# Reordering the hand-over from attention to the first MoE steps: value sums, weight splits and snapshots in other places of the engines' programs

**Profiler page.** One profiled execution on the slowest core, in us unless ns is written; L12 is line 12 of the kernel. 1 busy time (PEld: TensorE's weight loads), 2 busy tenths in 40 slices (PEclk: granted clock), 3 DMA queues, 4 the chain that ended last, 5 costly groups with the idle time before them and its releaser, 6 DMA issues.

```text
span 835.6 us, 13851 instructions
## 1 busy us (share of the span) xinstructions
PE 814.5 (97%) x5014; PEld 800.9 (96%) x5014; DVE 537.9 (64%) x1194; ACT 399.3 (48%) x859; POOL 556.5 (67%) x414
## 2 busy tenths in 40 slices
PE   5889999999999999999999999999999999999998
PEld 4688999999999999999999999999999999999998
DVE  6888656666655665665665665665665666666665
ACT  3865454444454454433434344444555554554541
POOL 3688655656655799566566588787488787466450
PEclk9989999999999999999999999999999999999999
DMA  9945233142211122122122121121122122321102
GB/s 281 281 126 189 90 117 106 51 153 74 97 52 70 51 84 89 51 76 95 51 82 90 51 88 65 51 93 59 51 74 79 50 82 72 126 86 67 51 1 76
DMA packets 26420, 74.72 MB, mean 89 GB/s; under 512 B 14704, under 2 KB 15856, under 8 KB 20208
## 3 DMA queue, kind: packets, MB, share of 16 engines
q1 hardware_dynamic: 26352, 73.84, 26.9%
HBM read 70.66 MB, written 3.17 MB: 88 GB/s over the span
## 4 chain that ended last, share of the span: by engine, by line
PE 90%; POOL 3%; ACT 3%; issue 2%; DVE 2%; DMA 1%; SPq 0%; DVEq 0%; ACTq 0%; POOLq 0%
PE bank L1155 29%; PE bank L1157 29%; PE bank L1156 29%; ACT prob L676 1%; PE bank L1110 1%; PE bank L1147 1%; PE bank L1121 1%; DMA v_cols<-v_t 1%; POOL wu_lo L536 1%; POOL wd_lo L548 1%; DVE masked L889 0%; POOL xb_other_lo L572 0%; DVE v_sum L877 0%; POOL wd_lo L564 0%; ACT xb_first_hi L737 0%
## 5 line engine op out<-in xcount | busy, mean ns | idle before, releaser
L957 DVE TENSOR_TENSOR xa<-bank,xa 128x384 f32<-128x384 f32 x352 | 195.8, 557 | 219.9 <-PE bank L1157 215.5
L1155 PE MATMUL bank<-h_hi,wd_hi 128*128 128x384 f32 x768 | 257.3, 335 | 0.3 <-DVE xa L955 0.2
L1157 PE MATMUL bank<-h_lo,wd_hi 128*128 128x384 f32 x768 | 256.7, 334 | 0.0
L1156 PE MATMUL bank<-h_hi,wd_lo 128*128 128x384 f32 x768 | 256.6, 334 | 0.0
L548 POOL TENSOR_TENSOR wd_lo<-stage,wd_hi 128x1024 fp32r<-128x1024 f32 x47 | 113.1, 2406 | 165.5 <-ACT wd_hi L719 165.5
L760 ACT ACTIVATE h_hi<-bank 128x384 fp32r<-128x384 f32 x192 | 94.5, 492 | 230.6 <-DVE bank L990 183.3
L1155 PEld LDWEIGHTS bank<-h_hi,wd_hi 128*128 128x128 f32 x768 | 144.2, 188 | 2.4 <-issue 1.5
L1156 PEld LDWEIGHTS bank<-h_hi,wd_lo 128*128 128x128 f32 x768 | 144.2, 188 | 0.0
L1157 PEld LDWEIGHTS bank<-h_lo,wd_hi 128*128 128x128 f32 x768 | 144.2, 188 | 0.0
L536 POOL TENSOR_TENSOR wu_lo<-stage,wu_hi 128x1024 fp32r<-128x1024 f32 x47 | 113.9, 2424 | 0.2 <-ACT wu_hi L707 0.2
L1155 PE MATMUL bank<-xb_other_hi,wu_hi 128*128 128x384 f32 x336 | 112.3, 334 | 0.3 <-ACT snap L744 0.3
(11 more groups left out here) (79 smaller groups left out, 1271.3 us busy)
## 6 DMA issues: line engine op xcount, KB each, us to landing
stage<-weights SPq DMA_DIRECT2D x48, 1024.0 KB, 4.9
k_win<-k_w SPq DMA_DIRECT2D x8, 720.0 KB, 7.7
v_win<-v_w SPq DMA_DIRECT2D x8, 576.0 KB, 8.7
q_bd<-q_t SPq DMA_DIRECT2D x16, 192.0 KB, 8.2
p_bc<-p_rows SPq DMA_DIRECT2D x8, 384.0 KB, 4.8
v_cols<-v_t SPq DMA_DIRECT2D x6, 384.0 KB, 5.9
out<-xa SPq DMA_DIRECT2D x4, 384.0 KB, 7.6
out<-xa SPq DMA_DIRECT2D x8, 192.0 KB, 1.9
```

What stands on the lines that cost most here:

```text
L957: nc.vector.tensor_tensor(at, y_bank(g, t), at, ALU.add).then_inc(y_taken, 1)
L1155: nc.tensor.matmul(dst, w_h, a_h, start=first, stop=False, skip_group_check=True)
L1156: nc.tensor.matmul(dst, w_l, a_h, start=False, stop=False, skip_group_check=True)
L1157: return nc.tensor.matmul(dst, w_h, a_l, start=False, stop=last, skip_group_check=True)
```

**Timings so far.**

| what | value |
|---|---|
| median of three runs | 837.34 us (836.52 to 837.48) |
| the profiled execution's own time | 837.34 us |
| its span in the trace | 835.6 us |
| TensorE busy | 814.5 us, 97% |
| VectorE / ScalarE / GpSimd busy | 537.9 / 399.3 / 556.5 us |
| granted TensorE clock, 36 to 48 us | 0.89 |
| granted TensorE clock, 48 to 52 us | 0.50 |
| granted TensorE clock, 56 us on | 1.00 |

**Reference program.**

```python
# attention: (2, 8, 768, 64), blocks of 32, window 16
k_sum = k.reshape(B, H, nb, block, D).max(axis=3)
v_sum = v.reshape(B, H, nb, block, D).mean(axis=3)
scores_l = where(|i - j| < 16, scale * q @ k.T, -1e9)
scores_s = scale * q @ k_sum.T + log(block)
a = softmax(concatenate([scores_l, scores_s], -1))
attn = a @ concatenate([v, v_sum], axis=2)
# x = attn as (1536 tokens, 512)
p = domain_probs / (domain_probs.sum(-1, keepdims=True) + 1e-9)
moe = sum over 4 experts e of p[:, e:e+1] * (maximum(x @ w1[e], 0) @ w2[e])    # 512 -> 1024 -> 512
h = moe @ w_in                                                             # 512 -> 2048
out = (h * sigmoid(1.702 * h)) @ w_out                                     # 2048 -> 512
```

**Patch.** It moves calls within the programs of five engines and their slots; no call is added or removed, and no size changes.

- The sums over value blocks (VectorE), their turning (TensorE) and their means (ScalarE) are made one slot earlier for units 1 to 3. GpSimd's spreading of them stays in its slots.
- The split of the downward weights of step 0 moves: on ScalarE from slot 14 to slot 13, on GpSimd from step 0 to slots 14 and 15.
- In step 1, ScalarE's program goes from `keep(1,1)`, `exponent(12)`, `high_hidden(1,"C11")`, `high_moved(0,5)`, `high_raw(2)` to `exponent(12)`, `high_raw(2)`, `high_hidden(1,"C11")`, `keep(1,1)`, `high_moved(0,5)`.
- In step 1, VectorE's program has `low_moved(4)` after `take_y(0,0)`, `low_hidden(1,"C11")` ahead of `take_y(0,1)`, and `value_sums(4)` after `take_y(0,3)`.

```diff
--- before.py
+++ after.py
@@ -260,11 +260,6 @@
         def turned(g):
 
             return [KT] if g == 1 else unit_after(g, 1)
-
-        def values_due(slot, lag):
-
-
-            return [u for u in range(KT) if slot - lag == GROUPS * u + L_SUM + (u > 0)]
 
         def keys_due(slot):
 
@@ -600,13 +595,16 @@
                     normalize(k)
                 for u in keys_due(slot):
                     spread_key_maxima(u)
-                for u in values_due(slot, 2):
+                for u in unit_starting(slot, L_MEAN + 1):
+                    if u == 0:
+                        spread_value_means(u, kwin_done, 2)
+                for u in unit_starting(slot, L_MEAN + 2):
                     if u:
                         spread_value_means(u, norm_done, slot - L_NORM + 1)
-                    else:
-                        spread_value_means(u, kwin_done, 2)
                 if slot in (11, 12):
                     low_first(slot - 11)
+                if slot in (14, 15):
+                    low_first(slot - 12)
 
             for g in range(STEPS):
                 ph, part = preparing(g)
@@ -657,9 +655,6 @@
                     low_moved(ph, 1)
                 if part == 4:
                     low_moved(ph, 5)
-                if g == 0:
-                    low_first(2)
-                    low_first(3)
                 if g + 1 < STEPS:
                     low_down(g + 1)
                 for u in unit_after(g, 1):
@@ -767,7 +762,7 @@
                 for k in group(slot, L_TRANS):
                     if on_act(k):
                         copy_prob_t(k)
-                for u in values_due(slot, 1):
+                for u in unit_starting(slot, L_MEAN):
                     value_means(u)
                 if slot == 10:
                     high_raw(0)
@@ -775,7 +770,6 @@
                     high_moved(0, 0)
                 if slot == 13:
                     high_moved(0, B12)
-                if slot == 14:
                     high_down(0, 0)
                     high_down(0, 1)
                 if slot == 16:
@@ -796,26 +790,23 @@
                 soon = ph == 1
                 keep(g, 0)
                 if g == 1:
-
                     high_moved(0, 4)
                     high_down(1, 0)
                     high_down(1, 1)
-                    keep(1, 1)
                     exponent(B_GROUPS)
-                    high_hidden(1, "C11")
+                if more:
+                    high_raw(g + 1)
+                if ffn:
+                    sigmoid(g, "C11")
+                high_hidden(g, "C11")
+                for k in step_group(g):
+                    if g > 1:
+                        exponent(k)
+                for k in step_group(g - 1):
+                    take_x(k)
+                keep(g, 1)
+                if g == 1:
                     high_moved(0, 5)
-                    high_raw(2)
-                else:
-                    if more:
-                        high_raw(g + 1)
-                    if ffn:
-                        sigmoid(g, "C11")
-                    high_hidden(g, "C11")
-                    for k in step_group(g):
-                        exponent(k)
-                    for k in step_group(g - 1):
-                        take_x(k)
-                    keep(g, 1)
                 if more:
                     high_sums(g + 1)
                 if part == 0:
@@ -1015,7 +1006,7 @@
                         copy_prob_t(k)
                 for u in keys_due(slot):
                     key_maxima(u)
-                for u in values_due(slot, 0):
+                for u in unit_starting(slot, L_SUM):
                     value_sums(u)
                 if slot == 1:
                     normalize_weights()
@@ -1041,7 +1032,6 @@
             sum_first(3)
             low_moved(3)
             sum_first(4)
-            low_moved(4)
 
             for g in range(1, STEPS):
                 if g == 1:
@@ -1050,13 +1040,14 @@
                     mask_scores(B_GROUPS)
                     gate(1, "C11")
                     take_y(0, 0)
-                    value_sums(KT)
+                    low_moved(4)
+                    low_hidden(1, "C11")
                     take_y(0, 1)
-                    low_hidden(1, "C11")
                     invert_sums(B_GROUPS)
                     take_y(0, 2)
                     low_moved(5)
                     take_y(0, 3)
+                    value_sums(KT)
                 else:
                     take_y(g - 1, 0)
                     low_hidden(g - 1, "C12")
```

**Estimate beforehand.** From step 1 on TensorE's matmuls were taken to bound the kernel, so a hole there stays in the time. The sum was 837.3 + 4.0 (late P4) - 0.8 (attention stage) + 0.5 (clock) = 841.0 us, range 838.9 to 843.2.

**Effect.** Change in run time: +0.96%.

The changed kernel takes 845.61 us (844.2 to 846.78, four runs) against 837.41 us (836.52 to 838.55, four runs of the kernel before); the ratio is 1.0096, 95% interval 1.0077 to 1.0116. It is 8.2 us slower. The profiled execution took 845.02 us, with a span of 843.2 us. The diff moves calls in the programs of four engines, GpSimd, ScalarE, VectorE and TensorE, not of five.

The account below looks back on a forecast made before the run.

Parts of the forecast that it names:

- The rival: Follow-up runs' rival: attention-stage slots cause the loss; hardly any of the 8.2 us returns with ScalarE's order back; no chance given.
- The hole ahead of P7: Step 1, TensorE: snapshot after P6 stands behind the next weights' split, so P7 starts about 4.7 us late.
- the chain feeding GpSimd's second weight sum: Step 1, GpSimd: claimed untouched, so the second weight sum stays at 68.02 to 68.75 us and the split starts after it.
- The wait for the value sum: Step 1: value sum follows the fourth y tile; TensorE's turn waits until about 75.9 us, P4 starts near 78.8.
- The clock: TensorE: the hole may bring back the 0.50 clock, under a half likely, for 1 to 2 us; +0.5 in the sum.
- The attention stage: Moved value sums: ScalarE's exponentials come 0.9 us earlier once, for other units the delay only changes place; -0.8 us.
- P4 late by 4.0 in the forecast: Step 1, TensorE: P4 starts near 78.8 us instead of 74.84, +4.0 us, absorbing the old 1.4 us wait for normalized scores.

**Why the prediction was right on the side and wrong on the size.**

The forecast was 841.0 us, within 838.9 to 843.2, and 85 in 100 for slower; the kernel took 845.61 us against 837.41, so it lost 8.2 us where 3.7 were forecast.

**The main cause.** In step 1 the changed programs of ScalarE and VectorE leave TensorE, which bounds the kernel from there on, without work. The product P7 can't start before ScalarE has taken the snapshot of the bank after P6; ScalarE now takes it behind the split of the next weights, and that split waits for GpSimd's weight sums; VectorE makes the low part of the fourth sum, which P7 reads, and the value sum, which TensorE turns ahead of P4, later than before. With both orders put back and all else as changed the kernel took 838.45 us against 838.19 for the one before (ratio 1.0008, interval 0.9983 to 1.0032). With ScalarE's order alone changed it took 841.84 (ratio 1.0049); with VectorE's order and the slots changed, ScalarE's order put back, 839.94 (1.0035). In the traces, the stretch from the first matmul on `xb_last` in step 0 to P1 of step 2 grows from 24.34 us by 3.9, 3.5 and, with both, 7.7 us. The rival, that the changed slots of the attention stage cost the time, fell with the 1.0008.

**The hole ahead of P7, forecast 70.8 us for its start, measured 72.19.** The mechanism was right: in the changed kernel's trace TensorE stands idle for 5.26 us ahead of P7, until the snapshot is there. The step that failed is the sentence that the chain feeding GpSimd's second weight sum isn't touched. That sum started at 69.48 us, where the forecast kept the old 68.02. The chain runs late, by work of GpSimd and VectorE that now falls together. The split of the downward weights of step 0, put ahead of the weight sums, took 3.95 us there, against 2.73 before, and GpSimd's later splits came beside VectorE's subtraction of step 0, which ScalarE waits for. The rows of the changed kernel:

```profile
47.48 3.95 POOL L559 TENSOR_TENSOR wd_lo<-stage,wd_hi 128x512 fp32r<-128x512 f32 x2
...
59.17 1.85 POOL L537 TENSOR_TENSOR wu_lo<-w_sum,wu_hi 128x768 fp32r<-128x768 f32 x1
...
59.68 2.15 DVE L932 TENSOR_TENSOR xa<-xa 128x768 f32<-128x768 f32 x1
...
67.50 1.32 DVE L938 TENSOR_TENSOR xb_last_lo<-xa,xb_last_hi 128x768 fp32r<-128x768 f32 x1
...
67.95 1.45 POOL L520 TENSOR_TENSOR w_sum<-stage 128x256 f32<-128x256 f32 x1
```

The subtraction at 59.68 took 0.97 us before, and ScalarE's split of the downward weights went from 63.16 to 64.41 us with it. GpSimd's split behind that took 0.5 us less (2.37 against 2.87). The weight sum at 67.95 took 0.74 before; now it stands beside VectorE's low part, itself 1.32 instead of 0.94. Together: 1.25 - 0.50 + 0.71, about the 1.46 us by which the second weight sum is late. With VectorE's order put back and the slots as changed, the subtraction at that place took 0.95 us, the weight sum 0.72, and P7 started at 70.75, near the forecast. The other traces agree. The weight sum took 1.44 to 1.46 us in all four with VectorE's new order, and 0.72 to 0.74 in all four with the old one, where it stands beside the value sum, which reads one tensor, and not beside the low part, which reads two. The subtraction took 0.95 us in the two traces with changed slots in which GpSimd's split had ended before it, 1.44 and 1.45 in the two with 0.6 us of overlap, and 1.98 and 2.15 with 1.2 and 1.3 us. There GpSimd's split had begun first; with ScalarE's order alone changed a split began 0.2 us after the subtraction, and it was the split that took longer (1.91 us against 1.29) and the subtraction 0.95. So the weight sum's part belongs to VectorE's new order; the slots make the first collision possible, and whether and how long it comes differs from run to run. That the two explain the whole 1.4 us is argued from these rows; no run took one of them out by itself.

The Trainium skill, in GPSIMD Engine Reference, section 1 (Specifications), says that GpSimd shares its SBUF interfaces with VectorE, with contention where VectorE's instruction has two SBUF inputs. The rows above agree: each of VectorE's two subtractions has both its tensors in SBUF.

**The wait for the value sum.** The forecast gave 8.0 us from P7 to P4 with VectorE's new order, at full clock. (Its steps add up to 7.6: the 0.33 us in which TensorE turns the value sum isn't named among them.) With the hole ahead of P7 filled by other matmuls and so the clock at 1.00 it was 8.38. This term held. VectorE's order had a second cost that the forecast passed over, since the snapshot's wait hides it: P7 waits for the low part of the fourth sum, 1.96 us with ScalarE's order put back and 1.85 with the snapshot alone moved back.

**The clock, given under a half and 0.5 us in the sum.** This is the term most undersized, and the second step that failed. The granted clock fell to 0.50 in the hole and stayed so through P7 and two downward tiles, 18 matmuls at 0.32 us instead of 0.17. With 28 matmuls put into the hole the clock stayed at 1.00, P7 to P4 shrank by 2.0 us (10.40 to 8.38), and the ratio went from 1.0096 to 1.0060, about 3.0 us of 837.5; the two intervals just overlap, so the trace carries the size better than the times do. How much is lost differs from trace to trace: with ScalarE's order alone changed, the hole was 4.60 us and only 10 matmuls ran at 0.32. The forecast had the evidence, 0.50 at 48 to 52 us after thin work, and should have taken a hole of five microseconds with no work at all as the likelier way to it.

The Trainium skill, in TensorE: Matmul & The Clock Gate, under "What's actually happening", says that the throttled state is the default and activity releases it; the filled hole agrees. On the same page, under "Wait — 56ns, not 53.3ns?", the Trainium skill has back-to-back matmuls start N/1.2 GHz apart while cold; for these 384 columns that is an estimate of 0.32 us, and the trace shows 0.32. Its rule for warm would give an estimate of 0.16 us, and the trace shows 0.17.

**The attention stage, forecast -0.8 us.** Not seen. The forecast named no wait for the loads of the value sums. Unit 3's value sum, one slot earlier, waited 1.79 us for its load in the changed kernel's trace; it waited in five of the six traces with changed slots, for 0.40 to 2.48 us, and in neither of the two with the old ones. The two kernels reach step 0's first matmul on `xb_last` at 54.77 and 54.84 us, but single traces differ by several microseconds here. With the slots alone changed the ratio was 1.0008; its interval still holds a gain of 0.8 us or a loss of 2.7, so the sign stays open.

**The sum again**, from P4 late by 4.0 in the forecast to 7.75 measured: 1.4 for P7's later start, 2.0 for the clock behind it, 0.4 for what lies between P7 and P4 at full clock. Against the forecast's 841.0 us the kernel took 4.6 more: these 3.8, less the 0.5 that the forecast had allowed for the clock, plus the 0.8 that the attention stage did not give, make 4.1; the 0.5 left over lies outside the measured stretch and was not traced to a cause.

**What to carry to other kernels.**

When engines run their programs in order, a call that another engine needs soon must not stand behind one that waits for a slow third engine; and check all that stands behind the wait, on both engines, since with the snapshot alone moved back the ratio was still 1.0091, against 1.0096 with the whole change. When a forecast opens a hole in TensorE's work, price the clock behind it too: here 5.3 us of hole brought 2.0 us of half-rate matmuls more. And a stretch of the trace that leaves out the noisy part of the program (here 24.34 against 32.02 us) separates causes better than totals that vary by several microseconds.

**What the hardware showed that I had not expected.**

The clock also fell without a long hole. With the snapshot alone moved back, TensorE was busy 4.00 of every 4 us from 52 to 68 us, then stood idle for 1.85 us, and its steps went to 0.32 us from 71.45, half a microsecond after work had resumed:

```profile
68.78 0.34 PE L1150 MATMUL bank<-h_lo,wd_hi 128*128 128x384 f32 x1
70.97 0.44 PE L1148 MATMUL bank<-xb_last_hi,wu_hi 128*128 128x384 f32 x1 [1.85 <-DVE xb_last_lo L940]
71.45 0.52 PE L1150 MATMUL bank<-xb_last_lo,wu_hi 128*128 128x384 f32 x1
71.77 0.52 PE L1148 MATMUL bank<-xb_last_hi,wu_hi 128*128 128x384 f32 x1
```

With VectorE's order and the slots changed and ScalarE's order not, there were two holes of 1.96 and 1.80 us with 3.4 us of work between them. The first left the clock at 1.00; the slow steps began at 73.41 us, 1.3 us after work had resumed at 72.09:

```profile
73.23 0.35 PE L1150 MATMUL bank<-h_hi,wd_lo 128*128 128x384 f32 x1
73.41 0.50 PE L1151 MATMUL bank<-h_lo,wd_hi 128*128 128x384 f32 x1
73.70 0.52 PE L1149 MATMUL bank<-h_hi,wd_hi 128*128 128x384 f32 x1
```

So a hole of about 1.9 us brought the half clock in one trace and not in the other. The kernel before, with one hole of 1.40 us, kept 1.00. And 28 matmuls that compute nothing needed, put into the changed kernel's hole, made it about 3 us faster (ratio 1.0060 against 1.0096, each to runs of the kernel before beside it), 2.0 us of it behind P7 at full clock in the trace.

What one engine's instruction costs also depended on its neighbour: the same subtraction of VectorE took from 0.95 to 2.15 us, more the longer it overlapped with a split that GpSimd had begun before it.
